# Sixty-four-column products in the tile loop, with old state, scaled q and low weights on other engines

## The diff under test

The state update and the products from the state and for the logits are made in halves of 64 columns; the update makes only the diagonal quarters. The scaling of the old state goes from VectorE to ScalarE, that of q from VectorE to GpSimd, and the low parts of the first weights from GpSimd to VectorE. The first update and first new state move ahead of the loop's other work, the scans of the scale of q ahead of the first scores, and the first warming products read a block of zeros. Six tiles are held instead of eight, the last tile's logits have a bank of their own, and TensorE is given more warming products before the first expert.

```diff
-    HELD = 8
+    HELD = 6
...
+        def gate_bank(t):
+            return psL if t < NT - 1 else psK
...
-        names = ("lam_in anti_done decay_done scale_done ident_done zeros_done wg_in"
+        names = ("lam_in blank_done anti_done decay_done scale_done ident_done zeros_done wg_in"
...
+            pool.memset(zrows[:, 0:P], 0.0).then_inc(s["blank_done"], 1)
...
-            pool.memset(zrows[:, :], 0.0).then_inc(s["zeros_done"], 1)
+            pool.memset(zrows[:, P:D], 0.0).then_inc(s["zeros_done"], 1)
...
                 if u >= 2:
-                    pool.wait_ge(s["update_ps"], u - 1)
+                    pool.wait_ge(s["update_ps"], 2 * (u - 1))
...
-            def first_low(k):
-                c = early_chunk(k)
-                pool.wait_ge(s["half_done"], k + 1)
-                pool.tensor_tensor(out=parts[0][1][:, c, :], in0=raw[:, c, :], in1=parts[0][0][:, c, :].bitcast(F32),
-                                   op=ALU.subtract).then_inc(s["first_l"], 1)
+            def scale_q(t):
+                if t >= 2:
+                    pool.wait_ge(s["o_ps"], t - 1)
+                pool.wait_ge(qk_in[t % RING], 16 * (t // RING) + 16)
+                pool.tensor_tensor(qsT[t % 2], qk_sb[t % RING][:, 0, :, :], qscale, ALU.mult).then_inc(s["qs_done"], 1)
...
             decayed_k(1)
+            pool.wait_ge(s["scale_done"], HP)
+            scale_q(1)
+            pool.wait_ge(s["blank_done"], 1)
...
                     decayed_k(t)
-                if t - 3 in range(CH):
-                    first_low(t - 3)
+                if has_state(t):
+                    scale_q(t)
...
+            def old_state(t):
+                u = nth_update(t)
+                act.wait_ge(s["scale_done"], HP)
+                act.wait_ge(s["state_done"], u)
+                for pair in range(HP):
+                    act.activation(dstate[:, pair, :], state[(u - 1) % 2][:, pair, :], ACT.Copy,
+                                   scale=qscale[:, pair, P - 1:P]).then_inc(s["dstate_done"], 1)
...
+                if t + 1 < NT and hands_on(t + 1) and has_state(t + 1):
+                    old_state(t + 1)
...
-            def scale_q(t):
-                if t >= 2:
-                    dve.wait_ge(s["o_ps"], t - 1)
-                dve.wait_ge(qk_in[t % RING], 16 * (t // RING) + 16)
-                dve.tensor_tensor(qsT[t % 2], qk_sb[t % RING][:, 0, :, :], qscale, ALU.mult).then_inc(s["qs_done"], 1)
-
-            def old_state(t):
-                u = nth_update(t)
-                dve.wait_ge(s["state_done"], u)
-                dve.tensor_tensor(dstate, state[(u - 1) % 2], qscale[:, :, P - 1:P].to_broadcast([P, HP, P]), ALU.mult).then_inc(s["dstate_done"], 1)
-                dve.wait_ge(s["dstate_done"], nth_update(t) - t // NC)
+            def first_low(k):
+                c = early_chunk(k)
+                dve.wait_ge(s["half_done"], k + 1)
+                dve.tensor_tensor(out=parts[0][1][:, c, :], in0=raw[:, c, :], in1=parts[0][0][:, c, :].bitcast(F32),
+                                  op=ALU.subtract).then_inc(s["first_l"], 1)
...
                 u = nth_update(t)
-                dve.wait_ge(s["update_ps"], u + 1)
+                dve.wait_ge(s["update_ps"], 2 * (u + 1))
...
                     dve.wait_ge(s["o_ps"], t)
+                if has_state(t):
+                    dve.wait_ge(s["dstate_done"], HP * (u - t // NC))
...
-                dve.tensor_copy(logits[:, t, :], psL[:, 0:E + 1]).then_inc(s["logits_done"], 1)
+                dve.tensor_copy(logits[:, t, :], gate_bank(t)[:, 0:E + 1]).then_inc(s["logits_done"], 1)
...
+            for pair in range(HP):
+                powers(qscale[:, pair, :], lam_sb[:, pair:pair + 1], anti[:, :], 1.0, ALU.bypass).then_inc(s["scale_done"], 1)
...
             decayed_scores(0)
-            for pair in range(HP):
-                powers(qscale[:, pair, :], lam_sb[:, pair:pair + 1], anti[:, :], 1.0, ALU.bypass).then_inc(s["scale_done"], 1)
-            dve.wait_ge(s["scale_done"], HP)
             for t in range(NT):
+                if t == 0:
+                    new_state(t)
...
                     decayed_scores(t + 1)
-                if hands_on(t):
-                    if has_state(t):
-                        old_state(t)
+                if hands_on(t) and t > 0:
                     new_state(t)
-                if t + 1 < NT and has_state(t + 1):
-                    scale_q(t + 1)
+                if t - 3 in range(CH):
+                    first_low(t - 3)
...
-            pick_tile(NT - 1, psL[:, 0:E + 1])
+            pick_tile(NT - 1, gate_bank(NT - 1)[:, 0:E + 1])
...
-            dve.tensor_scalar(slots[:, :], psS0[:, 0:COLS], behind[:, 0:1], None, ALU.add).then_inc(s["slots_done"], 1)
+            dve.tensor_scalar(slots[:, :], psX[:, 0:COLS], behind[:, 0:1], None, ALU.add).then_inc(s["slots_done"], 1)
...
             pe.sem_inc(s["y_ps"], FIRST)
-            pe.wait_ge(s["ident_done"], 1)
...
-            keep_warm(16)
+            pe.wait_ge(s["blank_done"], 1)
+            for _ in range(8):
+                pe.matmul(psL[:, 0:P], lhsT=zrows[:, 0:P], rhs=zrows[:, 0:P], start=True, stop=True)
+            pe.wait_ge(s["ident_done"], 1)
+            halves = [slice(DH * i, DH * (i + 1)) for i in range(2)]
...
                 for pair in range(HP):
-                    c = slice(pair * P, (pair + 1) * P)
-                    mm = pe.matmul(psU[:, c], lhsT=kdec[u % 2][:, c], rhs=kv_sb[t % RING][:, 1, c], start=True, stop=True)
-                mm.then_inc(s["update_ps"], 1)
+                    for a in range(2):
+                        c = slice(pair * P + a * DH, pair * P + (a + 1) * DH)
+                        mm = pe.matmul(psU[DH * a:DH * (a + 1), c], lhsT=kdec[u % 2][:, c], rhs=kv_sb[t % RING][:, 1, c],
+                                       start=True, stop=True)
+                        if pair == HP - 1:
+                            mm.then_inc(s["update_ps"], 1)
...
                 for pair in range(HP):
-                    mm = pe.matmul(psO[:, pair * P:(pair + 1) * P], lhsT=state[u % 2][:, pair, :], rhs=qsT[t % 2][:, pair, :],
-                                   start=False, stop=True, skip_group_check=True)
+                    for r in halves:
+                        mm = pe.matmul(psO[r, pair * P:(pair + 1) * P], lhsT=state[u % 2][:, pair, r], rhs=qsT[t % 2][:, pair, :],
+                                       start=False, stop=True, skip_group_check=True)
...
                 pe.wait_ge(s["xT_done"], t + 1)
-                pe.wait_ge(s["logits_done"], FIRST + t)
+                pe.wait_ge(s["logits_done"], FIRST + min(t, NT - 2))
                 for a in range(KD):
-                    mm = pe.matmul(psL[:, 0:E + 1], lhsT=xT_of(t)[:, a, :], rhs=wg_sb[:, a, :], start=(a == 0), stop=(a == KD - 1))
+                    for r in halves:
+                        mm = pe.matmul(gate_bank(t)[r, 0:E + 1], lhsT=xT_of(t)[:, a, r], rhs=wg_sb[:, a, :], start=(a == 0), stop=(a == KD - 1))
...
             scores(0)
-            keep_warm(6)
+            update(0)
...
                     scores(t + 1)
-                if hands_on(t):
+                if hands_on(t) and t > 0:
...
                       start=True, stop=True).then_inc(s["run_ps"], 1)
-            held_transposes(2)
+            held_transposes(1)
...
             pe.matmul(psK[:, 0:E], lhsT=ones[:, :], rhs=upto[:, NT - 1:E * NT:NT], start=True, stop=True).then_inc(s["place_ps"], 1)
-            held_transposes(4)
-            pe.wait_ge(s["keep_done"], FIRST + NT - HELD + 6)
+            held_transposes(HELD - 3)
...
                 pe.wait_ge(s["slot_col_done"], n + 1)
-                mm = pe.matmul(psS0[:, 0:COLS], lhsT=slot_row[:, n, :], rhs=slot_col[:, n, :], start=(n == 0), stop=(n == NT - 1))
+                mm = pe.matmul(psX[:, 0:COLS], lhsT=slot_row[:, n, :], rhs=slot_col[:, n, :], start=(n == 0), stop=(n == NT - 1))
...
+                    if a == 1:
+                        keep_warm(4, psQ)
...
-            keep_warm(20, psQ)
+            keep_warm(26, psQ)
...
             pe.wait_ge(s["first_l"], CH)
+            keep_warm(8, psQ)
...
                 if e > 0:
```

## The computation

```python
# attention, heads of 64, in blocks; lam is one decay per head
out_b = ((q_b @ k_b.T) * decay_mask) @ v_b + (q_b * lam_pow) @ state
state = lam_block * state + (k_b * rev_pow).T @ v_b
# experts: a token takes its own argmax or keeps the expert of the token before
logits = x @ w_gate
local = sigmoid(x @ w_local)
e = argmax(logits[s]) if s == 0 or local[s] < 0.5 else prev_e
out[s] = softmax(logits[s])[e] * (relu(x[s] @ w1[e]) @ w2[e])
# gated layer
k = relu((mu_k * x + (1 - mu_k) * x_prev) @ w_k)
out = sigmoid((mu_r * x + (1 - mu_r) * x_prev) @ w_r) * (k * k @ w_v)
```

## The kernel as it stood

| What | us |
|---|---|
| Three runs, median | 463.48 (462.03 to 463.54) |
| Profiled execution, its own time | 461.96 |
| Its span | 460.2 |
| TensorE busy in the span | 439.4 (95%) |
| VectorE, ScalarE, GpSimd busy | 263.3, 193.2, 90.7 |
| Stretch 17.67 to 34.40 (three tiles): TensorE busy | 16.73 |
| The same stretch: VectorE, ScalarE, GpSimd busy | 13.27, 5.47, 6.19 |

### Profiler output for the unedited kernel

The page is one execution under the profiler, slowest core; times in us unless marked ns, Lnnn a source line. Parts: engine busy times, 40 slices in busy tenths (PEclk is TensorE's granted clock), DMA queues, the critical chain, the costliest instruction groups (busy, mean ns, idle before and its releaser), DMA issues.

```text
span 460.2 us, 8062 instructions
## 1 busy us (share of the span) xinstructions
PE 439.4 (95%) x2837; PEld 395.6 (86%) x2837; DVE 263.3 (57%) x453; ACT 193.2 (42%) x307; POOL 90.7 (20%) x102
## 2 busy tenths in 40 slices
PE   8999998799999999999999984999999999999997
PEld 7888986698989898989898963998898899889985
DVE  6886877645747474848383836974445254535401
ACT  1233323528181717172726343875336153633400
POOL 5158720302323232313141410000000000000000
PEclk9999998799999999999999995999999999999999
DMA  8999834471929292929295407100000010000001
GB/s 313 402 408 382 326 116 184 115 253 37 376 80 381 69 376 78 360 97 354 103 336 212 161 24 247 50 0 25 23 25 0 24 45 0 23 23 23 0 24 46
DMA packets 27421, 70.43 MB, mean 153 GB/s; under 512 B 3136, under 2 KB 3136, under 8 KB 27392
## 3 DMA queue, kind: packets, MB, share of 16 engines
q1 hardware_dynamic: 23568, 59.78, 35.3%
q0 software_dynamic: 2816, 9.18, 5.4%
q10 hardware_dynamic: 1008, 1.08, 0.7%
HBM read 59.27 MB, written 10.75 MB: 152 GB/s over the span
## 4 chain that ended last, share of the span: by engine, by line
PE 91%; DMA 3%; DVE 2%; issue 1%; ACT 1%; SPq 1%; POOL 0%; POOLq 0%; DVEq 0%; ACTq 0%
PE bank L1086 25%; PE bank L1088 25%; PE bank L1087 25%; PE bank L982 3%; PE bank L1006 2%; PE bank L1016 2%; PE bank L1024 2%; PE bank L995 2%; PE bank L1096 2%; PE bank L1033 1%; DMA keep<-y_dram 1%; PE bank L970 1%; DMA x_tok<-x_dram,slots 1%; DMA x_dram<-kv_sb 1%; DMA y_dram<-y_sb,y_slots 1%
## 5 line engine op out<-in xcount | busy, mean ns | idle before, releaser
L840 DVE TENSOR_TENSOR wl<-raw,wh 128x1024 fp32r<-128x1024 f32 x64 | 73.4, 1217 | 2.0 <-ACT wh L508 2.0
L1086 PE MATMUL bank<-xh,wh 128*128 128x256 f32 x256 | 73.4, 287 | 0.5 <-DVE xl L854 0.5
L1087 PE MATMUL bank<-xl,wh 128*128 128x256 f32 x256 | 73.2, 286 | 0.0
L1088 PE MATMUL bank<-xh,wl 128*128 128x256 f32 x256 | 73.1, 286 | 0.0
L508 ACT ACTIVATE wh<-raw 128x1024 fp32r<-128x1024 f32 x64 | 61.7, 1054 | 2.3 <-issue 1.3
L1086 PEld LDWEIGHTS bank<-xh,wh 128*128 128x128 f32 x256 | 49.9, 195 | 1.2 <-DVE xl L854 0.9
L1086 PE MATMUL bank<-wh,hh 128*128 128x512 f32 x128 | 50.6, 396 | 0.0
L1087 PEld LDWEIGHTS bank<-xl,wh 128*128 128x128 f32 x256 | 49.9, 195 | 0.3
L1087 PE MATMUL bank<-wl,hh 128*128 128x512 f32 x128 | 49.9, 390 | 0.0
L1088 PE MATMUL bank<-wh,hl 128*128 128x512 f32 x128 | 49.9, 390 | 0.0
L1088 PEld LDWEIGHTS bank<-xh,wl 128*128 128x128 f32 x256 | 49.9, 195 | 0.0
(11 more groups left out here) (179 smaller groups left out, 828.5 us busy)
## 6 DMA issues: line engine op xcount, KB each, us to landing
raw<-in_w_dram SPq DMA_DIRECT2D x64, 512.0 KB, 6.8
qk_sb<-in_qk_dram SPq DMA_DIRECT2D x12, 512.0 KB, 7.4
kv_sb<-in_kv_dram SPq DMA_DIRECT2D x12, 512.0 KB, 6.4
keep<-y_dram SPq DMA_DIRECT2D x12, 256.0 KB, 4.7
out_dram<-o_sb SPq DMA_DIRECT2D x12, 256.0 KB, 2.0
x_dram<-kv_sb SPq DMA_DIRECT2D x8, 256.0 KB, 3.0
raw<-in_w_k_dram SPq DMA_DIRECT2D x4, 512.0 KB, 10.2
raw<-in_w_v_dram SPq DMA_DIRECT2D x4, 512.0 KB, 7.8
```

Of the source, the lines that this page charges most:

```text
L840: dve.tensor_tensor(parts[1 - p][1][:, c, :], raw[:, c, :], parts[1 - p][0][:, c, :].bitcast(F32), ALU.subtract).then_inc(s["part_l"], 1)
L1086: pe.matmul(ps, lhsT=a_high, rhs=b_high, start=start, stop=False)
L1087: pe.matmul(ps, lhsT=a_high, rhs=b_low, start=False, stop=False)
L1088: return pe.matmul(ps, lhsT=a_low, rhs=b_high, start=False, stop=stop)
```

## Forecast, written ahead of the run

The prediction took TensorE's back-to-back products to bound the tile loop, with vector work only needing to stay hidden. Loop 2.2 - transposes 1.0 + head 1.5 + routing 1.0 + clock 1.2 = 4.9 us, giving 458.6 us, range 455.5 to 462.0.

## Measured

Change in run time: -2.4%.

The kernel after took 451.61 us (451.30 to 452.46, four runs), the kernel before 463.13 us (462.03 to 463.54, four runs): a ratio of 0.9758, with a 95% interval of 0.9735 to 0.9780. The gain is 11.5 us; the forecast was 4.9 us, and its range ended at 455.5 us. The profiled execution after took 452.46 us, with a span of 450.7 us; it is the slowest of its four, and the one of before the fastest of its four, so the two spans differ by only 9.5 us.

A forecast was written before the change was run, and what follows sets the result against it.

The forecast's parts named there:

- the loop's term: Tile loop: products from the state and update in 64-column halves save about 2.2 us over ten tiles.
- two more tiles transposed there: Tile loop: two more tiles transposed inside it cost about 0.5 us each, minus 1.0 us in the sum.
- The logits in halves: Tile loop: the logits made in halves were taken as unchanged, so no gain was counted.
- The update was bounded below: Tile loop: halved stream puts the update between 1.02 us and the logits' 0.79 us, 0.07 to 0.30 us less.
- The products from the state: Tile loop: 1.09 us becomes 1.02 us, as for the 64-column products of the chunk, 0.07 us less.
- The routing: First gather, released by the held tiles' stores: six held and an own bank for the last logits gain 1.0 us.
- The head: Before the loop: earlier scans and first update bring TensorE into its steady row 1.5 us sooner; arriving inputs limit it.
- The warming products: Before the first expert: full clock would save up to 2.7 us; possible delay of first transposes, so 1.2 us counted.
- The feared way to a slower end: Tile loop: in-order queues couple VectorE and ScalarE, eight tiles each lose 0.7 us, giving 466 us; slower 0.06.

## Looking back

### Why the prediction was wrong

The main cause of the 11.5 us is that three full-width products of the tile loop (the update of the state, the products from the state and the logits), split into halves of 64 columns, shortened the chain of products that TensorE makes for one tile by 1.11 us, from 5.57 to 4.46 us. With that split alone, put into the kernel before, the time fell by 6.0 us (456.66 against 462.62 us), and its trace shows 5.0 us of that in the loop; with the split alone taken out of the kernel after, the time stood at 459.51 us, 8 us behind the whole change.

**The step that failed is the size of the loop's term.** The prediction was right that TensorE bounds the loop and that less work on VectorE buys nothing by itself: with the split taken out of the kernel after, a whole tile of the loop takes the old 1.09, 1.09, 1.02, 1.09, 0.79 and 0.49 us, and the loop 53.65 us, although VectorE has given q and the old state away. But it put the split at 2.2 us over the loop, against which it set 1.0 us for two more tiles transposed there. This net 1.2 us became 7.0 us in the trace. For one tile it had counted 0.07 us for the products from the state, 0.07 to 0.30 us for the update and nothing for the logits, 0.37 us at most; in the trace the products of a tile became 1.21 us shorter, and the transposes behind them 0.10 us longer. Three of its readings were off, and a fourth term was missing:

- The logits in halves were taken as unchanged, without a reason given. They went from 0.79 to 0.42 us. The profile shows each fp32 product as two blocks, a block being one weight load with its product. Eight full-width blocks came at 99 ns each (0.79 / 8), sixteen half-width ones at 26 ns (0.42 / 16): twice as many blocks in half the time. The rows by group below (line, engine, operation, names, shapes, count, busy, mean ns, idle) show the weight loads at 192 and 138 ns, longer than the spacing in both kernels, so loads overlap in both, and in halves far more. The Trainium skill states in TensorEngine Tiling (Array Packing), Key Properties, that different tiles of the array can load weights and multiply in parallel; the trace agrees with that, with 26 ns against 99 ns, but no run here looks at the overlap of one load with one product by itself.
- The update was bounded below by those same full-width logits, at 0.79 us. It went from 1.09 to 0.61 us, below the bound. Here the blocks became half as wide and, since only the diagonal quarters are made, each streamed 64 columns instead of 128; no run separates the two.
- The products from the state were put at 1.02 us, the cost of the products within the chunk, which already had 64 columns. Those stood behind a full-width update. Behind a half-width one they cost 0.88 us themselves, and the ones from the state 0.87.
- That the products within the chunk would also gain, 0.14 us a tile, was not in the sum. A time in the chain includes the change from one form to the other: with the logits alone put back at full width they took 0.99 us behind half-width products, against 0.79 us among full-width ones.

Before the change:

```profile
L1024 PEld LDWEIGHTS bank<-wg_sb,keep 128*128 128x128 f32 x64 | 7.8, 192 | 0.7 <-issue 0.7
```

After it:

```profile
L1046 PEld LDWEIGHTS bank<-wg_sb,keep 128*64 128x64 f32 x96 | 3.6, 138 | 0.4 <-ACT keep L480 0.4
```

The sum over a tile is firm; how it is shared out among the products depends on where one ends and the next begins. The figures here are those of the chain of waits, the order in which each step released the next; from the start of one product to that of the next, the update takes 1.09 and 0.52 us and the logits 0.81 and 0.52.

**Where the shorter products went.** Nine updates at 0.48 us, ten products from the state at 0.22, eleven logits at 0.37 and nine chunks at 0.14 make 11.9 us. Two more transposed tiles at 0.59 us cost 1.2, and four that were transposed there before cost 0.10 us more each. That leaves 10.3 us by the chain. The windows of the whole loop (stretch, length, busy of PE, PEld, DVE, ACT and POOL, granted clock, DMA share, GB/s), first of before and then of after, agree within 0.2 us: TensorE's busy time fell by 10.1 us, from 52.82 to 42.71. The loop fell by only 7.0 us, because TensorE's idle time rose by 3.1 us, from 0.42 to 3.53.

```profile
13.14:66.38 53.24, 52.82 (x577) 47.81 (x577) 41.57 (x78) 16.52 (x23) 28.22 (x15) 1.00 0.89 341
```

```profile
11.67:57.91 46.24, 42.71 (x826) 39.84 (x824) 35.31 (x66) 25.95 (x55) 21.72 (x19) 1.00 1.03 403
```

Of that idle time 2.9 us are waits for q and k that are still on their way, and 0.7 us waits for ScalarE's copies. The transfers filled the loop: the DMA share rose from 0.89 to 1.03 over it, and a block of q and k took 12.8 us to land instead of 7.4 (medians). With the eight weight transfers of the loop cut to half their bytes (the first expert then computes with half of its weights used twice) the waits for q and k went, the loop took 44.25 us, and the time was 449.89 us. With only the logits back at full width these waits went too: TensorE was busy 5.05 us longer in the loop, and of that only 1.5 us showed there, at 453.04 us for the whole kernel.

**The moves between engines mattered in second place.** The split alone gave 6.0 us, everything else alone 3.1 us, both together 11.5 us. The 6.0 us is uncertain by 2.3 us either way, so these times alone do not show that the two help each other. The loops in the traces do: the split took 5.0 us off the loop of the kernel before (53.24 to 48.20 us), and 7.4 us off it with the rest of the change in place (53.65 to 46.24 us). In the kernel with the split alone TensorE waited 1.9 us for q scaled on VectorE and 0.7 us for k scaled on GpSimd; after the whole change it waits for neither. Which of the three moves did this was not run.

**The smaller terms.** The traces of all six kernels, cut at the same events (the second tile's update, the last tile's logits, the first gather, the first expert product, the last copy of the experts' results), show which of the other terms belong to the change. All times are in us.

| Kernel | Head | Loop | Routing | To the experts | Experts | Rest |
|---|---|---|---|---|---|---|
| Before | 13.14 | 53.24 | 12.91 | 6.56 | 188.55 | 185.80 |
| Before, with the split | 11.67 | 48.20 | 12.97 | 6.63 | 189.09 | 185.80 |
| After, without the split | 11.61 | 53.65 | 12.34 | 7.59 | 186.93 | 185.94 |
| After, logits at full width | 11.28 | 47.76 | 12.30 | 6.89 | 186.90 | 186.12 |
| After, half the weight transfers | 11.84 | 44.25 | 11.89 | 7.35 | 186.91 | 186.07 |
| After | 11.67 | 46.24 | 11.85 | 6.71 | 186.90 | 187.33 |

The routing came near the forecast (1.0 us forecast): it took 11.85 to 12.34 us in the four kernels with six held tiles and a bank of its own for the last logits, and 12.91 and 12.97 us in the two without. What released the first gather was not the point: with the split alone it, too, waited for VectorE's slots, with eight tiles held, and with everything else alone it waited for the stores, with six held.

The head came out at the forecast 1.5 us (1.47 in the trace), but as far as the runs show by luck. With the split alone the scans stood in their old place, and the second tile's update also started at 11.67 us. The same first scores took 1.41 us there and 2.08 us in the kernel before, the same four scans 1.36 and 2.18 us. Those 1.49 us are the whole difference between the two heads, and no change of order made them. In the kernel before, one scan started beside GpSimd's scaling of k; with the split alone none did.

The warming products did what they were put there for: the first 4 us of the expert products ran at a granted clock of 1.00 (2.4 GHz throughout) in the four kernels that have them, and at 0.53 and 0.50 (1.2 GHz for nearly all or all of the time) in the two that have not. The expert stretch was 1.65 us shorter than in the kernel before. The way there was 0.15 us longer in the kernel after, and up to 1.03 us longer in the other three; 1.2 us net had been counted.

Behind the experts 1.53 us were lost again in the profiled execution of the kernel after. That is this execution's and not the change's: the three other kernels with the same instructions there took 185.94 to 186.12 us. TensorE stood idle for 7.95 us in the hand-over to the gated layer both before and after; what followed ran at a granted clock of 0.60 instead of 0.67 in the windows below, first of before and then of after, in the order of columns given above.

```profile
274.40:289.85 15.45, 6.38 (x32) 5.63 (x33) 10.90 (x18) 7.58 (x13) 1.10 (x1) 0.67 0.63 221
```

```profile
263.37:280.47 17.10, 7.94 (x33) 6.83 (x34) 11.72 (x20) 8.26 (x14) 1.10 (x1) 0.60 0.58 199
```

The feared way to a slower end, that the in-order queues couple and a tile loses 0.7 us, did not come: TensorE waited 0.7 us for ScalarE in the whole loop.

### What to carry to other kernels

Where full-width fp32 products with short streams (9 to 128 columns here) fill TensorE back to back, try them in halves of 64 columns, and put them next to others of that form: read their cost from the spacing of blocks that are in halves on all sides, and do not take a full-width product with a short stream as the lower bound. Before counting the gain, see what comes second: here the transfers, already at a share of 1.0 in the first part of the loop, held back some 2 us, which came out when half of the weight bytes were left out. Moving work off another engine gains nothing while TensorE is the bound, and can still matter once TensorE is faster: with the split alone TensorE began to wait for VectorE and GpSimd. And before a term is called right because its number came true, look for it in a kernel that lacks its cause.

### What the runs showed of the hardware that was not expected

- Sixteen half-width fp32 blocks that stream nine columns took 0.42 us, eight full-width ones 0.79 us; sixteen half-width blocks that stream 64 columns took 0.61 us, eight full-width ones that stream 128 took 1.09 us.
- The same sixteen products within the chunk took 0.88 us behind a half-width update and 1.02 us behind the scores, in one and the same kernel. Full-width logits took 0.79 us behind full-width products and 0.99 us behind half-width ones, in two kernels.
- VectorE's scaling of q, with two inputs in SBUF, took 0.69 us alone and 2.85 us when it started 0.04 us behind a GpSimd operation of 2.35 us; it ended 0.54 us behind that operation, as if it had stood still meanwhile. The Trainium skill calls the ports that the two share an exclusive lock in SBUF — State Buffer, section SBUF: two separate sides; the trace agrees, with these 2.85 us.
